# Expert layer of an fp32 attention and mixture-of-experts kernel: the first product with split weights and a turned result

### What is the reference?

```python
x = attention(q, k, v)                      # 1152 tokens x 512
e_idx = np.argmax(x @ w_gate, axis=1)       # 8 experts
for e in range(8):
    mask = e_idx == e
    h = np.maximum(x[mask] @ w1[e], 0.0)    # 512 -> 1024
    ye = h @ w2[e]                          # 1024 -> 512
    out[mask] = gate_w[mask, None] * eom[mask, e, None] * ye
h = out @ w_in                              # 512 -> 2048, then mish
return g @ w_out                            # 2048 -> 512
```

### Which lines change?

In the first product the tokens become the stationary operand (xs_hi, xs_lo), and w1 is split into fp32r parts in 8 pieces of 512 columns, in a ring of four. Each piece takes three matmuls of 512 columns. The result comes out with tokens on the partitions, so it is copied with ReLU to h_sb and turned back in two halves before it is split. GpSimd takes one of the 8 pieces of w1 and four of the 8 blocks of w2. The weights of the experts have three slots instead of four; the memory of the fourth holds the ring of w1 and the first part of w_in.

```diff
...
-    XS_RING = 2
     FILL_AHEAD = 1
-    FILL_AT = 2
+    TURN_H_AT = 5
...
-    RING = 4
+    RING = 3
+    W1_RING = 4
+    FT1_SIDE = (1, 2, 3, 6)
+    FT1_MAIN = (0, 4, 5, 7)
+    W1_PIECES = 8
...
-        ring_at += [region, region + SLOT_BYTES]
-        xsT_at = region + 2 * SLOT_BYTES
-        stage_at = xsT_at + DT * XS_RING * P * 4
+        ring_at.append(region)
+        last_at = region + SLOT_BYTES
+        xsT_at = last_at + SLOT_BYTES
...
+        w1_hi = sb("w1_hi", [P, W1_RING, D], F32R, w1_ring_at)
+        w1_lo = sb("w1_lo", [P, W1_RING, D], F32R, w1_ring_at + W1_RING * D * 4)
+        xs_hi = sb("xs_hi", [P, DT, P], F32R, xsT_at)
+        xs_lo = sb("xs_lo", [P, DT, P], F32R, xsT_at + DT * P * 4)
...
-            load_expert(3, 3)
             def wait_expert(e):
                 sp.wait_ge(s2_done, FT1 * (sp.value_load(bounds[0:1, e + 1:e + 2], min_val=1, max_val=SLOT_TILES) + 1))
             sp.wait_ge(bounds_ready, 1)
-            for n in range(RING):
-                wait_expert(n)
-                load_expert(RING + n, n)
             w_in_rows = w_in.rearrange("(t p) f -> p t f", p=P)
             w_out_rows = w_out.rearrange("(t p) d -> p t d", p=P)
-            for n in range(2):
-                wait_expert(RING + n)
+            def load_w_in(n):
                 sp.dma_start(w_in_sb[n][:, :, :], w_in_rows[:, n * HALF:(n + 1) * HALF, :]).then_inc(w_in_landed[n], 16)
-            for n in range(2):
-                wait_expert(RING + 2 + n)
+            def load_w_out(n):
                 sp.dma_start(w_out_sb[n][:, :, :], w_out_rows[:, n * HALF2:(n + 1) * HALF2, :]).then_inc(w_out_landed[n], 16)
+            for e in range(NE - RING):
+                wait_expert(e)
+                load_expert(RING + e, e % RING)
+                if e == 0:
+                    load_w_in(0)
+            wait_expert(NE - 3)
+            load_w_in(1)
+            wait_expert(NE - 2)
+            load_w_out(0)
+            wait_expert(NE - 1)
+            load_w_out(1)
...
+            def pool_expert(t, e, look_ahead):
+                n = e % RING
+                def w2_split(f):
+                    m = FT1_SIDE.index(f)
+                    pool.wait_ge(s2_done, FT1 * (t + 1) + f - W2_RING + 1)
+                    pool.sem_inc(piece_begun, 1)
+                    pool.tensor_copy(w2_hi[:, f % W2_RING, :], ring[n][1][:, f, :]).then_inc(w2_side_hi, 1)
+                    pool.wait_ge(w2_side_hi, len(FT1_SIDE) * t + m + 1)
+                    pool.tensor_tensor(w2_lo[:, f % W2_RING, :], ring[n][1][:, f, :],
+                                       w2_hi[:, f % W2_RING, :].bitcast(F32), ALU.subtract).then_inc(w2_side_ready, 1)
+                def w1_split(i):
+                    pool.wait_ge(w1_used, W1_PIECES * (t + 1) + i - W1_RING + 1)
+                    pool.sem_inc(piece_begun, 1)
+                    pool.tensor_copy(w1_hi[:, i % W1_RING, :], w1_piece(n, i)).then_inc(w1_end_hi, 1)
+                    pool.wait_ge(w1_end_hi, t + 1)
+                    pool.tensor_tensor(w1_lo[:, i % W1_RING, :], w1_piece(n, i),
+                                       w1_hi[:, i % W1_RING, :].bitcast(F32), ALU.subtract).then_inc(w1_end_ready, 1)
+                pool.wait_ge(w_landed[n], 32 * (e // RING) + 32)
+                w2_split(1)
+                w2_split(2)
+                look_ahead(e)
+                w1_split(W1_PIECES - 1)
+                w2_split(3)
+                w2_split(6)
+            pool.wait_ge(bounds_ready, 1)
+            pool.wait_ge(tables_done, 1)
+            pool.wait_ge(first_placed, 1)
+            expert_tiles(pool, pool_expert)
...
+            def turn_h(t, half):
+                pe.wait_ge(h1_copied, 2 * t + half + 1)
+                for m in range(DT):
+                    last = pe.transpose(hT_bank[half][:, m * P:(m + 1) * P], h_sb[:, m * P:(m + 1) * P], ident[:, :])
+                last.then_inc(h1_turned, 1)
             pe.wait_ge(bounds_ready, 1)
             pe.sem_inc(s2_done, FT1)
+            pe.sem_inc(w1_used, W1_PIECES)
             def pe_expert(t, e, look_ahead):
-                n = e % RING
-                w1_e = ring[n][0]
-                pe.wait_ge(w_landed[n], 32 * (e // RING) + 32)
                 pe.wait_ge(xs_copied, t + 1)
+                for i in range(W1_PIECES):
+                    half, d = i // DT, i % DT
+                    if i < W1_PIECES - 1:
+                        pe.wait_ge(w1_lo_ready, (W1_PIECES - 1) * t + i + 1)
+                    else:
+                        pe.wait_ge(w1_end_ready, t + 1)
+                    if i == 0:
+                        pe.wait_ge(xs_lo_ready, t + 1)
+                    xh, xl = xs_hi[:, d, :], xs_lo[:, d, :]
+                    wh, wl = w1_hi[:, i % W1_RING, :], w1_lo[:, i % W1_RING, :]
+                    for k, (x, w) in enumerate(((xh, wh), (xh, wl), (xl, wh))):
+                        last = pe.matmul(h1_bank[half], x, w, start=(d == 0 and k == 0), stop=(d == DT - 1 and k == 2))
+                    last.then_inc(w1_used, 1)
+                    if i == TURN_H_AT:
+                        turn_h(t, 0)
+                look_ahead(e)
+                pe.wait_ge(y1_copied, t + 1)
                 for f in range(FT1):
-                    pe.wait_ge(h1_ready, FT1 * t + f + 1)
-                    for d in range(DT):
-                        last = pe.matmul(h1_bank[f % 4][:, 0:P], w1_e[:, d, f * P:(f + 1) * P],
-                                         xsT[:, d, bass.ds((t % XS_RING) * P, P)], start=(d == 0), stop=(d == DT - 1))
-                    last.then_inc(h1_done, 1)
-                look_ahead(e)
-                turn_y(t)
-                for f in range(FT1):
-                    if f == FILL_AT:
+                    if f == 2:
+                        turn_h(t, 1)
                         pe.wait_ge(stage_landed, 16 * t + 16)
-                        pe.wait_ge(xs_copied, t + FILL_AHEAD)
                         fill_xs(t + FILL_AHEAD, fill_bank[0], stage)
-                    pe.wait_ge(h1_ready, FT1 * t + f + 5)
-                    pe.wait_ge(w2_lo_ready, FT1 * t + f + 1)
+                    if f == DT:
+                        turn_y(t)
+                    if f % DT == 0:
+                        pe.wait_ge(h1_hi_ready, 2 * t + f // DT + 1)
+                    if f in FT1_SIDE:
+                        pe.wait_ge(w2_side_ready, len(FT1_SIDE) * t + FT1_SIDE.index(f) + 1)
+                    else:
+                        pe.wait_ge(w2_lo_ready, len(FT1_MAIN) * t + FT1_MAIN.index(f) + 1)
                     hh, hl = hT_hi[:, f, :], hT_lo[:, f, :]
                     wh, wl = w2_hi[:, f % W2_RING, :], w2_lo[:, f % W2_RING, :]
                     for k, (h, w) in enumerate(((hh, wh), (hh, wl), (hl, wh))):
+                        if k == 2 and f % DT == 0:
+                            pe.wait_ge(h1_ready, 2 * t + f // DT + 1)
                         last = pe.matmul(y1_bank, h, w, start=(f == 0 and k == 0), stop=(f == FT1 - 1 and k == 2))
                     last.then_inc(s2_done, 1)
...
-                last = act.activation(xsT[:, half * HALF:(half + 1) * HALF, 0:P],
+                last = act.activation(xs_hi[:, half * HALF:(half + 1) * HALF, :],
                                       placed_bank[half][:, 0:HALF * P].rearrange("p (d n) -> p d n", d=HALF), ACT.Copy)
             last.then_inc(xs_copied, 1)
-            def copy_xs(t, bank, at):
+            def copy_xs(t, bank):
                 act.wait_ge(xs_filled, t)
-                act.activation(xsT[:, :, bass.ds(at * P, P)], bank[:, :].rearrange("p (d n) -> p d n", d=DT), ACT.Copy
+                act.activation(xs_hi[:, :, :], bank[:, :].rearrange("p (d n) -> p d n", d=DT), ACT.Copy
                                ).then_inc(xs_copied, 1)
             act.wait_ge(bounds_ready, 1)
             act.wait_ge(rows_ready, 1)
-            act.wait_ge(y1_copied, 1)
+            act.wait_ge(tables_done, 1)
...
+                def w1_high(i):
+                    act.wait_ge(w1_used, W1_PIECES * (t + 1) + i - W1_RING + 1)
+                    act.activation(w1_hi[:, i % W1_RING, :], w1_piece(n, i), ACT.Copy).then_inc(w1_hi_ready, 1)
+                def h1_copy(half):
+                    act.wait_ge(w1_used, W1_PIECES * (t + 1) + DT * (half + 1))
+                    act.activation(h_sb[:, :], h1_bank[half], ACT.Relu).then_inc(h1_copied, 1)
+                def h1_high(half):
+                    act.wait_ge(h1_turned, 2 * t + half + 1)
+                    act.activation(hT_hi[:, half * DT:(half + 1) * DT, :],
+                                   hT_bank[half].rearrange("p (m n) -> p m n", m=DT), ACT.Copy).then_inc(h1_hi_ready, 1)
                 act.wait_ge(w_landed[n], 32 * (e // RING) + 32)
-                for f in range(FT1):
-                    act.wait_ge(h1_done, FT1 * t + f + 1)
-                    act.activation(hT_hi[:, f, :], h1_bank[f % 4][:, 0:P], ACT.Relu).then_inc(h1_hi_ready, 1)
```

(121 more changed lines are left out.)

### Where does the old version spend its time?

The page is one execution under the profiler, slowest core; times in us unless marked ns, Lnnn a source line. Parts: engine busy times, 40 slices in busy tenths (PEclk is TensorE's granted clock), DMA queues, the critical chain, the costliest instruction groups (busy, mean ns, idle before and its releaser), DMA issues.

```text
span 677.2 us, 14740 instructions
## 1 busy us (share of the span) xinstructions
PE 665.2 (98%) x5135; PEld 593.5 (88%) x5135; DVE 504.7 (75%) x1180; ACT 409.8 (61%) x839; POOL 92.1 (14%) x136
## 2 busy tenths in 40 slices
PE   8999999999999999999999999999999999999996
PEld 6889898989898999579999999999998988899995
DVE  4777777777777777676666676676999998887873
ACT  5767676666666666554656475666676655445542
POOL 6714050505041200220000000000000000101001
PEclk9999999999999999999999999999999999999999
DMA  7679969898989510469990752041200000001001
GB/s 178 158 218 260 250 147 240 193 244 199 244 192 248 118 29 6 176 230 386 400 384 22 278 199 84 15 156 57 83 0 1 1 0 1 32 16 47 1 0 47
DMA packets 95351, 93.83 MB, mean 139 GB/s; under 512 B 41920, under 2 KB 70976, under 8 KB 94784
## 3 DMA queue, kind: packets, MB, share of 16 engines
q1 hardware_dynamic: 91536, 84.39, 43.0%
q10 hardware_dynamic: 2320, 4.00, 2.0%
q0 software_dynamic: 1440, 4.72, 1.8%
HBM read 59.80 MB, written 16.78 MB: 113 GB/s over the span
## 4 chain that ended last, share of the span: by engine, by line
PE 89%; DVE 5%; ACT 2%; issue 1%; DMA 1%; POOL 0%; ACTq 0%; DVEq 0%
PE score_banks L1163 14%; PE pvT L904 12%; PE turn L924 12%; PE score_banks L1193 11%; PE score_banks L1178 10%; PE score_banks L875 5%; PE score_banks L876 5%; PE score_banks L1215 4%; PE pvT L1215 4%; PE turn L1215 4%; PE score_banks L881 2%; PE turn L825 2%; PE turn L1141 1%; PE turn L1150 1%; PE score_banks L1078 1%
## 5 line engine op out<-in xcount | busy, mean ns | idle before, releaser
L1263 ACT ACTIVATE prob<-score_banks,nmax 128x1152 f32<-128x1152 f32 x72 | 88.0, 1222 | 51.9 <-DVE nmax L1529 51.9
L924 PE MATMUL turn<-ident,prob 128*128 128x128 f32 x648 | 102.4, 279 | 0.6 <-DVE probT L1585 0.6
L1163 PEld LDWEIGHTS score_banks<-xsT,w_slot 128*128 128x128 f32 x832 | 94.7, 192 | 2.0 <-issue 1.0
L1163 PE MATMUL score_banks<-xsT,w_slot 128*128 x832 | 95.1, 275 | 0.7 <-ACT xsT L1397 0.7
L1268 ACT ACTIVATE probT<-turn 128x384 f32<-128x384 f32 x144 | 69.9, 487 | 35.4 <-PE turn L924 35.4
L924 PEld LDWEIGHTS turn<-ident,prob 128*128 128x128 f32 x648 | 75.1, 141 | 15.0 <-issue 11.0
L904 PE MATMUL pvT<-probT,v_sb 128*64 128x128 f32 (+1 forms) x1404 | 85.9, 269 | 0.0
L904 PEld LDWEIGHTS pvT<-probT,v_sb 128*64 128x64 f32 x1404 | 69.5, 137 | 11.8 <-issue 11.8
L1750 DVE TENSOR_TENSOR w_lo<-w_slot,w_hi 128x512 fp32r<-128x512 f32 x104 | 69.1, 688 | 3.3 <-ACT w_hi L1423 3.2
L875 PE MATMUL score_banks<-kT,qT 128*128 128x384 f32 x192 | 70.7, 368 | 0.2
L1519 DVE TENSOR_REDUCE nmax_part<-score_banks 128x1 f32<-128x768 f32 x72 | 68.3, 948 | 2.7 <-PE score_banks L876 2.5
(11 more groups left out here) (261 smaller groups left out, 1334.6 us busy)
## 6 DMA issues: line engine op xcount, KB each, us to landing
w_slot<-moe_w SPq DMA_DIRECT2D x16, 2048.0 KB, 17.1
slots_dram<-zeros SPq DMA_DIRECT2D x8, 1472.0 KB, 10.6
raw_k<-k SPq DMA_DIRECT2D x16, 288.0 KB, 6.7
v_sb<-v SPq DMA_DIRECT2D x16, 288.0 KB, 4.9
w_in_sb<-moe_w_in SPq DMA_DIRECT2D x2, 2048.0 KB, 7.7
w_out_sb<-moe_w_out SPq DMA_DIRECT2D x2, 2048.0 KB, 9.2
raw_q<-q SPq DMA_DIRECT2D x14, 256.0 KB, 3.6
qT<-q_hi SPq DMA_DIRECT2D x28, 128.0 KB, 2.3
```

The costliest lines, as they stand in the source:

```text
L924: last = pe.transpose(bank[:, j * P:(j + 1) * P], prob[:, s % 2, c * KC + j * P:c * KC + (j + 1) * P], ident[:, :])
L1163: last = pe.matmul(h1_bank[f % 4][:, 0:P], w1_e[:, d, f * P:(f + 1) * P], xsT[:, d, bass.ds((t % XS_RING) * P, P)], start=(d == 0), stop=( ...
L1263: act.activation(prob[:, s % 2, :].rearrange("p (c n) -> p c n", c=NC), scores[s % 2][:, :, 0:KC], ACT.Exp, bias=nmax[:, s:s + 1], accum_o ...
```

### How fast was the old version?

| what | before |
|---|---|
| time, median of 3 runs (lowest to highest) | 677.74 us (677.65 to 679.31) |
| span of the profiled execution | 677.2 us |
| PE busy, weight loads busy | 665.2 us (98%), 593.5 us (88%) |
| DVE, ACT, POOL busy | 504.7 us (75%), 409.8 us (61%), 92.1 us (14%) |
| w_hi<-w_slot on ACT (L1423), 128x512 | x104, mean 0.627 us |
| w_lo<-w_slot,w_hi on DVE (L1750), 128x512 | x104, mean 0.688 us |
| k_hi<-k_turned and k_lo<-k_turned,k_hi on POOL, 128x384 | 0.505 and 1.001 us |
| x2T_hi<-turn on ACT (L1414), 128x512 | mean 0.602 us |
| granted TensorE clock in 20 us stretches from 300 to 520 us | 1.00 |

### Did it help?

Slower: a run takes 7.9% more time than it did.

| | before | after |
|---|---|---|
| time, median (lowest to highest) | 677.69 us (677.26 to 679.31) | 731.36 us (730.70 to 732.43) |
| ratio | | 1.0788, 95% interval 1.0771 to 1.0805 |
| span of the profiled execution | 677.2 us | 729.6 us |
| expert stage, from its first matmul to the dense layer's first | 293.60 to 469.72: 176.1 us | 295.74 to 521.45: 225.7 us |
| one tile: distance between two copies of y on DVE | 402.25 to 415.79: 13.54 us | 402.03 to 418.81: 16.78 us |

The account below looks back on a forecast made before the run. The prediction took TensorE to set the pace in the experts. TensorE's gain -12, tile stalls +12, w_in pieces +5 and the start +2 gave +7 us, shaded to +5: 683 us, range 671 to 691.

Parts of the forecast that it names:

- The step that failed: In each expert tile, GpSimd's five splits, about 2 us each, were claimed to fit in the tile.
- The gain on TensorE: In the experts, TensorE's work falls from 13.5 us a tile to about 12.6, 12 us less over 13 tiles.
- The stall at the boundary between tiles: Before each tile's first matmul, TensorE waits 1 us for the new split, 12 us in all.
- ScalarE's 1.48 us: ScalarE's time on a boundary between tiles; parts may not recur in a loop, so +7 us was shaded to +5.
- The pieces of w_in at two boundaries: After experts 5 and 6, w_in pieces stand ahead of the next tile's first split: 2.5 us twice.
- The start: Before the first tile, tables, rounding and subtraction now come ahead of TensorE's first matmul: about 2 us.
- the sum: Over the whole kernel, -12 + 12 + 5 + 2 = +7 us, shaded to +5.

Follow-up runs that it names:

- 693.7 us kernel: The changed kernel with GpSimd's share undone and the boundary between tiles shortened (turn of y and x2T earlier, DMA before the last w2 blocks): 693.70 us, ratio 1.0223.

### Why the forecast of 683 us was wrong

The direction was right (slower, given a chance of 0.66), the size was not: +5 us forecast, +53.7 measured, 731.4 us.

**The main cause of the 53.7 us is a collision of GpSimd and VectorE, worth 31 to 34 us.** With GpSimd's splits cut to 8 columns the kernel took 699.0 us; with full-sized writes but no reads, 697.6 us; with VectorE's weight subtractions fed from PSUM and all of GpSimd's work in place, 700.7 us; and with GpSimd's share given back to ScalarE and VectorE, 700.6 us. VectorE's subtraction for w1, from two SBUF tiles, took 938 ns on average beside GpSimd's splits, with single instances up to 1,774 ns, and 686 to 689 ns in each of those runs (in the third with one of its inputs in PSUM). This agrees with the Trainium skill, page "SBUF — State Buffer", section "Who interferes with whom": a VectorE instruction with two SBUF inputs contends with a GpSimd instruction that reads SBUF, and not with one that only writes it.

**The step that failed** was the sentence that GpSimd's five splits, about 2 us each, fit in a tile. The durations were right (0.61 and 1.28 us alone), and five of them are shorter than a tile, but each was counted on GpSimd's account alone. VectorE's eleven weight subtractions (7.2 us a tile) can't run beside GpSimd's five splits (9.5 us), so the one stands still where it meets the other, and TensorE waits: the tile became 16.8 us where about 13.5 was forecast. The sum of both, 16.7 us, is near the tile, but it isn't what sets the time: one or the other ran in only 15.5 us of a tile, and a single split a tile, with a sum of 11.7 us, still cost 6.4 us. The attention stage of the profile before did not warn: GpSimd's subtraction of 384 columns had 997 to 1,007 ns there, with no stretched instance. No row that was looked at had both kinds of operation at once.

**The gain on TensorE was there and small.** 24 matmuls of 512 columns start 0.23 us apart, 5.5 us against the 7.3 of the plain fp32 product, as forecast; with two turns of about 0.4 us TensorE's work falls by about 0.9 us a tile.

**The stall at the boundary between tiles was right in mechanism and size.** The forecast was that TensorE waits 1 us a tile, because ScalarE must go round its loop before it rounds the first piece of w1. It waited 1.4 us in the changed kernel, and 1.0 with GpSimd cut to 8 columns. The doubt whether ScalarE's 1.48 us between two loops recur inside one was unfounded: it was about 1.4 us inside one too.

**The pieces of w_in at two boundaries were undersized.** They are weights of the dense layer, split after experts 5 and 6, ahead of the next tile's first piece of w1. TensorE idled 5.1 us there, 3.7 more than at a plain boundary, where 2.5 was forecast; the collision is part of it, as with GpSimd on 8 columns the gap was 3.6 us. Behind the gap it ran some 14 matmuls with starts 0.42 us apart in place of 0.23, by estimate 14 x 0.2 = 2.8 us more. That would be 13 us at the two boundaries. Splitting all pieces after the last expert shortened the expert stage by only 5.7 us and the kernel by 3.4 (728.0 us), since VectorE was late for the dense layer then; so the 13 us are not shown.

**The start was undersized:** the first tile's first matmul came 3.4 us later against the tokens' turn, where 2 was forecast. That the clock was low there as well cost nothing: with TensorE kept busy across the gap its granted clock was 1.00 in place of 0.69 from 290 to 300 us, and the kernel took 731.6 us all the same.

**Without the collision the sum was still too low.** The forecast had +7 us before it was shaded to +5; the three runs that take the collision away and leave the rest (8 columns, writes only, PSUM operand) are 19 to 23 us above the kernel before. A tile took 14.1 us in the first of them where the sum had 13.5, 0.6 us x 13 = 8 us. The rest is the start and the two boundaries with pieces, and an exact split of it wasn't measured.

**What stays open:** with GpSimd's share undone, the boundary shortened, TensorE kept warm, ScalarE's first pieces of w1 started early and y copied on ScalarE the kernel took 692.5 us. Its tile took 14.2 us (two copies of y at 341.87 and 356.03) against 13.5 in the kernel before, although TensorE has less to do in one. Moving the copy of y from VectorE to ScalarE changed nothing by itself (694.5 us against 693.7). In the trace of the 693.7 us kernel TensorE's weight loads wait 13.5 us, in 26 places, for VectorE's subtractions of w2, 1.0 us a tile, part of it behind matmuls still running. So the waits from ScalarE's rounding over VectorE's subtraction to TensorE are suspected; no run singled them out.

### What carries over to other kernels?

A third engine is no free help for elementwise work. Count GpSimd's operations that read SBUF and VectorE's operations with two SBUF inputs into one sum: if it comes near the time of the loop body, the help will cost. A smaller sum clears nothing, since one split a tile, with a sum of 11.7 us in a tile of 14, already cost 6.4 us. Ask at each of GpSimd's operations which VectorE operation it will meet and who waits for that one. When GpSimd must share, let VectorE take an operand from PSUM where it can, and look for single stretched instances (shortest, median, longest) and not only at means. And before weights are split for cheaper matmuls, ask which engine must finish what before the first matmul of an iteration: a plain fp32 product that needs nothing split hides the loop's boundary and any work put there.

### What did the runs show of the hardware that was not expected?

- A single GpSimd split per tile, 1.9 us of work in a tile of 14, cost 6.4 us: 700.9 us with it and 694.5 us without. In the meetings looked at, whoever started first ran through. VectorE's subtraction issued at 375.66 beside a running GpSimd subtraction took 1.79 us, and the GpSimd one had itself been stretched from 1.28 to 1.81 us by a VectorE subtraction begun 0.03 us earlier.
- Full-width GpSimd writes (0.53 us for 128x512, ten in a tile) left VectorE's two-input subtraction at 688 ns.
- After gaps of 4.1 and 5.1 us, and of 3.6 us in the run with GpSimd on 8 columns, TensorE came back at the lower of its two clock levels (1.2 instead of 2.4 GHz), with matmuls of 512 columns 0.42 us apart in place of 0.23; after the gaps of 1.4 us at plain boundaries it did not. With the first gap filled by idle transposes the granted clock stayed at 1.00 and the starts lay 0.23 us apart.
